# Sixteen warm-up products between two halves of a chunk are left out

**Profiler page.** The page is one execution under the profiler, slowest core; times in us unless marked ns, Lnnn a source line. Parts: engine busy times, 40 slices in busy tenths (PEclk is TensorE's granted clock), DMA queues, the critical chain, the costliest instruction groups (busy, mean ns, idle before and its releaser), DMA issues.

```text
span 1125.0 us, 15393 instructions
## 1 busy us (share of the span) xinstructions
PE 1068.6 (95%) x5806; PEld 932.6 (83%) x5806; DVE 537.0 (48%) x865; ACT 565.1 (50%) x830; POOL 1.2 (0%) x11
## 2 busy tenths in 40 slices
PE   0697999999999999999999999999999999999997
PEld 0696889788888988888888878888888888888886
DVE  6857856767665665765225434233223222232211
ACT  6545766866756666675437655233323241342212
POOL 0000000000000000000000000000000000000000
PEclk9968999999999999999999999999999999999999
DMA  5772661743615424262303231010010100100000
GB/s 212 195 210 92 149 171 40 186 136 77 177 47 144 143 68 147 64 155 72 83 0 126 71 98 43 1 57 1 1 56 0 56 0 0 56 0 0 29 1 30
DMA packets 67010, 89.84 MB, mean 80 GB/s; under 512 B 4240, under 2 KB 56976, under 8 KB 66960
## 3 DMA queue, kind: packets, MB, share of 16 engines
q1 hardware_dynamic: 66960, 89.18, 27.8%
HBM read 60.70 MB, written 28.46 MB: 79 GB/s over the span
## 4 chain that ended last, share of the span: by engine, by line
PE 90%; DVE 3%; ACT 2%; DMA 1%; issue 1%; DVEq 1%; SPq 0%; ACTq 0%
PE ps L1077 60%; PE ps L1201 13%; PE ps L1101 4%; PE ps L1119 4%; PE ps L1118 4%; PE ps L1122 3%; PE ps L1103 1%; PE ps L1137 1%; DMA kring<-k_scr 1%; PE ps L1084 0%; DMA a<-in_a_rows 0%; DVE m L831 0%; ACT L554 0%; DVE qk L858 0%; DVE t L856 0%
## 5 line engine op out<-in xcount | busy, mean ns | idle before, releaser
L939 DVE TENSOR_TENSOR act_b<-act_a,ps 128x512 f32<-128x512 f32 x72 | 49.5, 688 | 262.9 <-ACT act_a L656 262.8
L656 ACT ACTIVATE act_a<-ps 128x512 f32<-128x512 f32 x72 | 43.1, 598 | 243.3 <-PE ps L1077 243.2
L908 DVE TENSOR_TENSOR act_lo<-act_b,act_hi 128x512 fp32r<-128x512 f32 x96 | 66.5, 692 | 145.8 <-ACT act_hi L609 142.0
L1077 PE MATMUL ps<-act_hi,wo_hi 128*128 128x512 f32 x288 | 118.7, 412 | 7.1 <-DVE act_lo L908 7.1
L1077 PE MATMUL ps<-x_hi,wi_hi 128*128 128x512 f32 x288 | 114.9, 399 | 1.6 <-DVE x_lo L898 1.5
L1077 PE MATMUL ps<-x_hi,wi_lo 128*128 128x512 f32 x288 | 113.8, 395 | 0.0
L1077 PE MATMUL ps<-x_lo,wi_hi 128*128 128x512 f32 x288 | 113.6, 394 | 0.0
L1077 PE MATMUL ps<-act_hi,wo_lo 128*128 128x512 f32 x288 | 113.1, 393 | 0.0
L1077 PE MATMUL ps<-act_lo,wo_hi 128*128 128x512 f32 x288 | 112.8, 392 | 0.0
L600 ACT ACTIVATE act_a<-ps 128x512 f32<-128x512 f32 x96 | 57.1, 595 | 96.5 <-PE ps L1077 95.3
L1201 PE MATMUL ps<-w_hi,act_lo 128*128 128x384 f32 x288 | 97.0, 337 | 0.0
(11 more groups left out here) (135 smaller groups left out, 2042.6 us busy)
## 6 DMA issues: line engine op xcount, KB each, us to landing
q_scr<-qst SPq DMA_DIRECT2D x24, 390.0 KB, 3.0
qring<-q_scr SPq DMA_DIRECT2D x48, 195.0 KB, 5.7
a<-in_a_rows SPq DMA_DIRECT2D x12, 768.0 KB, 5.8
qk<-in_qk_rows SPq DMA_DIRECT2D x12, 768.0 KB, 7.6
k_scr<-m SPq DMA_DIRECT2D x24, 384.0 KB, 3.3
kring<-k_scr SPq DMA_DIRECT2D x48, 192.0 KB, 6.2
vring<-in_v_rows SPq DMA_DIRECT2D x24, 192.0 KB, 6.3
x_dram<-xt SPq DMA_DIRECT2D x6, 768.0 KB, 3.3
```

Of the source, the lines that this page charges most:

```text
L656: act.activation(act_a[:], ps[:, ps_g + j % 2], ACT.Silu).then_inc(silu_done, 1)
L908: dve.tensor_tensor(act_lo[:, j % 2], act_b[:, j % 2], f32(act_hi[:, j % 2]), ALU.subtract).then_inc(g_ready, 1)
L939: dve.tensor_tensor(act_b[:, j % 2], act_a[:], ps[:, ps_v + j % 2], ALU.mult).then_inc(gated, 1)
L1077: done = pe.matmul(out_ap, w_, x_, start=flags[0] and i == 0, stop=flags[1] and i == n - 1)
```

**Timings so far.**

- time, median of 3 runs: 1127.4 us (1126.24 to 1134.31)
- profiled execution: time, span: 1126.67 us, 1125.0 us
- mean granted TensorE clock: 0.982 of full speed
- PE (TensorE matmul) busy: 1068.6 us, 95%
- PEld (TensorE weight load) busy: 932.6 us, 83%
- DVE (VectorE) busy: 537.0 us, 48%
- ACT (ScalarE) busy: 565.1 us, 50%
- chain that ended last, by engine: PE 90%, DVE 3%, ACT 2%, DMA 1%

**Computes.**

```python
# q, k, v, a_re, a_im: 4 batches, 8 heads, 768 steps, 48 wide
scale = np.minimum(mag, 0.999) / (mag + 1e-06)      # mag = |a_re + i a_im|
a_re_n, a_im_n = (a_re * scale, a_im * scale)
for t in range(S):
    ar, ai = (a_re_n[:, :, t, :, None], a_im_n[:, :, t, :, None])
    new_re = ar * S_re - ai * S_im
    new_im = ar * S_im + ai * S_re
    S_re, S_im = (new_re + np.einsum('bhd,bhe->bhde', k[:, :, t], v[:, :, t]), new_im)
    y[:, :, t] = np.einsum('bhd,bhde->bhe', q[:, :, t], S_re)
x = y.transpose(0, 2, 1, 3).reshape(B * S, H * D)
x = (np.maximum(x @ w_in, 0.0) ** 2) @ w_out        # 384 -> 2048 -> 384
xn = x / np.sqrt(np.mean(x * x, axis=-1, keepdims=True) + 1e-06) * rms_g
g = xn @ w_gate                                     # 384 -> 1536
out = (g / (1.0 + np.exp(-g)) * (xn @ w_val)) @ w_out2
```

**Change tried.** The call of `pe_warm` with 16 products, behind the wait on the rows of the second unit and ahead of group 4's scores, is taken out. The 36 products ahead of group 0 stay.

```diff
         pe_outputs(pe, 0, 3)
         pe_turn(pe, 0, 1, 4)
         pe.wait_ge(rows_ready, 2)
-        pe_warm(pe, 16)
         pe_scores(pe, 0, 4, 0)
         pe_scores(pe, 0, 5, 0)
         pe_outputs(pe, 0, 4)
```

**Effect.** The kernel now needs 0.62% more time.

Without the 16 products the kernel takes 1136.84 us (median of 10 runs, 1135.73 to 1139.53) against 1128.99 us before (10 runs, 1124.61 to 1134.38): a ratio of 1.0062 (of the mean times; the medians give 1.0070), 95% interval 1.0037 to 1.0086. The ten times before lie in two groups, six from 1124.6 to 1129.6 and four near 1134. The profiled execution before (1126.67 us) is of the lower group, so the two profiles differ by more than the medians: spans of 1125.0 and 1135.1 us, 10.1 us apart; the profiled execution after took 1136.87 us.

The account below looks back on a forecast made before the run. TensorE was taken as the chain around the change, with group 4's outputs held by ScalarE's key copy; at clock 0.50 the last turn comes 10.5 us later, 1127.4 + 10.5 = 1137.9 (1137.2 from the profile); predicted 1137.5 us, range 1129 to 1141.

Parts of the forecast that it names:

- The 5.44 us of products would bring group 4's outputs forward by at most about 0.6 us: Group 4's outputs need ScalarE's key copy, which ends at 77.70 us, so at most about 0.6 us is gained.
- The clock would be 0.50 for all of groups 4 to 7: TensorE, groups 4 to 7: clock stays at 0.50, where a two-group stretch takes 12.97 us instead of 7.22.
- The idle gap leaves the clock low, or puts it there: TensorE's idle gap of some 2.5 us before group 4's outputs leaves, or puts, the clock at 0.50.
- the prediction's other reason: Attention work after TensorE's idle time before 56.6 us stayed at 0.50; one batch's transposes and scores did not raise it.
- The sum: From 77.70 us, 12.06 and 12.97 us put the last turn at 102.73 instead of 92.20, 10.5 us later.
- Nothing takes the shift back: First MLP products wait for the last turn, chunk 1's remaining rows stand behind them; the 10.5 us stays.
- The strongest other way: Scores right behind the turn raise the clock, it survives the gap: 0.6 us gained, 1126.8 us; no separate chance given.

**Why the prediction was right.**

The main cause of the measured loss is TensorE's granted clock. Without the 16 products it stays at the lower level (0.50, 1.2 GHz) through the second half of the first chunk's attention (groups 4 to 7), and the stretch from group 4's outputs to the chunk's last turn (the transposes of the last batch's outputs for the MLP) takes 25.39 us (77.36 to 102.75) instead of 13.94 us (78.26 to 92.20). That is 11.45 us lost, against 0.58 us gained.

- *The 5.44 us of products would bring group 4's outputs forward by at most about 0.6 us, since they wait for a key copy that ScalarE cannot make before 77.2 us.* Right: 0.58 us. The products had covered a wait; without them TensorE stands idle for 2.43 us (forecast 2.5), and some 2.4 us more go into the two scores ahead of it, which run at the low clock.
- *The clock would be 0.50 for all of groups 4 to 7.* Right, and shown by the profile and by undoing it: 8 products put into that idle gap bring the clock back to 1.00 from 80 us and the time to 1127.7 us, a ratio to before of 1.0005 [0.9978, 1.0032]. A pause at the old place, with no products, took 1140.98 us with the clock at 0.50: the products were worth their work and not their delay.
- *The idle gap leaves the clock low, or puts it there.* The clock was low, but the gap was not needed for that. In the changed kernel the clock was low already and never rose, and taking away the gap alone, by copying the keys earlier, left it at 0.50 and gained 2.9 us (1133.9 us). What held is the prediction's other reason: the attention work ahead of the change had run at 0.50 without raising the clock, and the same work behind it did no more. Whether a gap can end a high clock stays open. With 8 products ahead of the scores, in place of 16, two profiles show the clock up at 73 to 76 us, a gap of 1.3 to 1.7 us, and 0.50 again from about 80 us (1134.5 and 1135.7 us); a profile with a gap of 0.55 us kept 1.00 up to 91 us (1125.05 us). But no run took the gap away there, and in the kernel before the clock fell between 91.0 and 91.5 us although TensorE had been busy throughout since 85 us.
- *The sum: 10.5 us, the last turn at 102.73 us.* It was at 102.75, and 10.87 us later when measured from the second turn, the one just ahead of the change. The price was read from the same kind of stretch at the low clock just ahead of the change (12.97 us from turn to turn), and the last such stretch after the change lasted 12.97 us (89.78 to 102.75). That the end agrees to 0.02 us is luck: group 4's outputs began 0.34 us before the forecast 77.70 us, and from there to the next turn it took 12.42 us (77.36 to 89.78) instead of 12.06.
- *Nothing takes the shift back.* Nearly right: 10.87 us at the last turn are 10.1 us in the span. Of the 0.8 us, 0.32 us had arisen before the second turn, which came that much earlier, and about 0.4 us after chunk 1's first scores. The profiled execution took 1136.87 us (forecast 1137.2), the median is 1136.84 us (1137.5). The medians lie only 7.85 us apart, because four of the ten runs before took some 1134 us. The prediction said nothing of this second group, though one of its three times, 1134.31 us, belongs to it.
- *The strongest other way: the scores raise the clock and it survives the gap, 1126.8 us.* It did not come about in the profile after: 0.50 from 70 us to the MLP. Whether a raised clock would have survived is not shown; in the two slower profiles with 8 products it was up ahead of gaps of 1.3 and 1.7 us and lost by about 80 us.

What stays open: no run near 1134 us of the kernel with all 16 products was profiled. The mean granted clock of the whole run is on record for three such runs (1133.15 to 1136.74 us), 0.975 to 0.978, and for thirteen of at most 1130.16 us, 0.981 to 0.988. So the clock was lower in the slower ones; where it was low is not shown. The profiles with 8 products suggest the same course (an early rise, an earlier end of the scores, a longer gap, the clock lost), but for 16 it is argued.

The Trainium skill, page "TensorE: Matmul & The Clock Gate", section "What's actually happening", says that the throttled clock is the default and that activity releases it, and that the moment of the rise varies from run to run. On the second point the traces agree: the same 8 products gave a mean granted clock of 0.68, 0.98 and 0.94 in 73 to 76 us. On the first, one stretch stands beside it: after the change TensorE was busy for all of 91 to 97 us, and the granted clock stayed at 0.50.

**What to carry to other kernels.**

Work whose result nobody reads can be the cheapest work of a kernel: ask first what TensorE would do in that time (here it would wait for another engine) and at which clock the next stretch would run, and look in the same trace for the same instructions at the other level, since they give the price directly. Here such products did most where the engine would stand idle, right ahead of the work that needs the clock: 8 in the gap gave the time that 16 ahead of the scores gave, while with 8 ahead of the scores six of seven runs took 1134.5 us or more, and both profiles among these six show the clock lost again. Such a kernel can have two groups of times with one instruction stream, as the one with 8 products shows, so one profile and a few runs may show only one of them.

**What the runs showed of the hardware beyond that.**

An earlier rise of the clock went with a slower run: with the same instructions, the profiles with 0.98 and 0.94 in 73 to 76 us took 1135.7 and 1134.5 us, and the one with 0.68 took 1125.05 us (on another chip). In the slower ones the faster scores ended in a longer wait for ScalarE, and the clock was low for some 20 us behind it; that the longer wait is what lost the clock is argued from these three profiles, not shown.
